# Two of five low-part tiles from VectorE to Pool, and another order of the last low products

**Profiler page.** The page is one execution under the profiler, slowest core; times in us unless marked ns, Lnnn a source line. Parts: engine busy times, 40 slices in busy tenths (PEclk is TensorE's granted clock), DMA queues, the critical chain, the costliest instruction groups (busy, mean ns, idle before and its releaser), DMA issues. The chain is left out here.

```text
span 532.3 us, 8994 instructions
## 1 busy us (share of the span) xinstructions
PE 519.1 (98%) x3355; PEld 453.6 (85%) x3355; DVE 319.0 (60%) x667; ACT 286.1 (54%) x580; POOL 35.4 (7%) x53
## 2 busy tenths in 40 slices
PE   8999999999999999999999999999999999999995
PEld 4566666658999998999999999899999999999993
DVE  4556677787557897874747484766435433354342
ACT  4677777874647785573627264665333333333340
POOL 5000000000732000000000000000002000020002
PEclk9999999999999999999999999999999999999999
DMA  5967774100779565636263522443001000010001
GB/s 117 248 169 209 199 212 154 24 1 2 248 254 333 185 210 201 215 140 238 83 233 115 204 80 79 163 141 93 1 1 59 2 0 1 0 60 0 2 0 60
DMA packets 51100, 63.01 MB, mean 118 GB/s; under 512 B 30512, under 2 KB 30544, under 8 KB 51056
## 3 DMA queue, kind: packets, MB, share of 16 engines
q1 hardware_dynamic: 48448, 57.38, 33.8%
q0 software_dynamic: 1520, 4.75, 2.4%
q10 hardware_dynamic: 1088, 0.30, 0.3%
HBM read 57.65 MB, written 4.77 MB: 117 GB/s over the span
## 5 line engine op out<-in xcount | busy, mean ns | idle before, releaser
L309 DVE TENSOR_TENSOR slot<-stage,slot 128x1024 fp32r<-128x1024 f32 x80 | 95.6, 1221 | 15.6 <-ACT slot L302 15.3
L1077 ACT ACTIVATE act_t<-ps,half 128x384 f32<-128x384 f32 x48 | 27.9, 581 | 109.1 <-PE ps L846 109.1
L302 ACT ACTIVATE slot<-stage 128x1024 fp32r<-128x1024 f32 x80 | 81.8, 1052 | 4.7 <-DMA stage<-in_moe_w_dram 3.0
L1481 DVE SCALAR_TENSOR_TENSOR act_t<-act_t 128x384 f32<-128x384 f32 x48 | 26.8, 559 | 91.3 <-ACT act_t L1077 91.3
L844 PE MATMUL ps<-y_t,slot 128*128 128x384 f32 x192 | 64.8, 338 | 0.0
L846 PE MATMUL ps<-y_t,slot 128*128 128x384 f32 x192 | 64.6, 336 | 0.0
L845 PE MATMUL ps<-y_t,slot 128*128 128x384 f32 x192 | 64.4, 336 | 0.0
L855 PE MATMUL ps<-slot,g_t 128*128 128x512 f32 x144 | 56.7, 394 | 0.7 <-DVE g_t L1474 0.7
L856 PE MATMUL ps<-slot,g_t 128*128 128x512 f32 x144 | 56.6, 393 | 0.0
L857 PE MATMUL ps<-slot,g_t 128*128 128x512 f32 x144 | 56.0, 389 | 0.0
L1034 ACT ACTIVATE hid<-ps 128x288 fp32r<-128x288 f32 (+3 forms) x64 | 24.5, 384 | 51.2 <-PE ps L786 50.9
(11 more groups left out here) (215 smaller groups left out, 1075.9 us busy)
## 6 DMA issues: line engine op xcount, KB each, us to landing
stage<-in_moe_w_dram SPq DMA_DIRECT2D x32, 1024.0 KB, 5.4
cb<-c_scratch SPq DMA_DIRECT2D x7, 576.0 KB, 4.9
stage<-in_moe_w_in_dram SPq DMA_DIRECT2D x6, 512.0 KB, 3.7
stage<-in_moe_w_out_dram SPq DMA_DIRECT2D x6, 512.0 KB, 3.6
x_sorted<-x_scratch SPq DMA_DIRECT2D x9, 258.0 KB, 4.4
q_nat<-in_q_dram SPq DMA_DIRECT2D x16, 128.0 KB, 2.6
v_nat<-in_v_dram SPq DMA_DIRECT2D x16, 128.0 KB, 2.5
cb<-c_scratch SPq DMA_DIRECT2D x14, 144.0 KB, 4.8
```

Of the source, the lines that this page charges most:

```text
L302: nc.scalar.activation(s[:, 0, at], stages[n_buf][:, at], ACT.Copy).then_inc(w_hi, 1)
L309: nc.vector.tensor_tensor(s[:, 1, at], stages[stage_of(g)[0]][:, at], s[:, 0, at].bitcast(F32), ALU.subtract).then_inc(w_lo, 1)
```

**Timings so far.**

| what | us |
|---|---|
| measured before, median of 3 runs (range) | 534.23 (533.23 to 534.36) |
| the profiled execution, own time | 534.07 |
| its span in the trace | 532.3 |
| TensorE busy | 519.1 (98% of the span) |
| VectorE, ScalarE, Pool busy | 319.0, 286.1, 35.4 |
| inverse of the gate's sum on VectorE: begins, takes | 126.19, 0.22 |
| first scaled row tile on ScalarE begins | 131.47 |
| first scatter on Pool begins | 133.07 |
| first load of sorted rows issued | 149.41 |

**Task.**

```python
x = attention(q, k, v, f)                      # (1152 tokens, 512)
expert_idx = argmax(x @ w_gate); gate_w = softmax(x @ w_gate)[expert_idx]
disp[e, pos] = x[i]                            # up to 288 tokens per expert, in order
h = maximum(disp @ w1, 0); y = h @ w2          # 8 experts, 512 -> 1024 -> 512
out[i] = gate_w[i] * y[expert_idx[i], pos[i]]  # 0 for a token over capacity
h = out @ w_in; g = where(h >= 1, h, where(h <= -1, 0, (h + 1)**2 / 4))
return g @ w_out
```

**Change tried.** Pool forms the gated rows of the second batch's tiles 5 and 6 in the buffer xr and subtracts their high parts to get the low parts; VectorE makes the low parts of tiles 7 to 9 only. ScalarE scales three row tiles instead of five ahead of expert 0's input. TensorE takes the low products of the last two tiles column block by column block.

```diff
-        ROWS_FIRST = 5
+        ROWS_FIRST = 3
+        POOL_LO = range(NT, NT + 2)
...
+        def token_rows(i):
+            b, t = divmod(i, NT)
+            return xl[:, b * HEADS:(b + 1) * HEADS, t, 0:D]
+
+        def scaled(i):
+            return xr[:, i, 0:DM].rearrange("p (h d) -> p h d", h=HEADS)
...
             pool.wait_ge(consts, 1)
+            pool.wait_ge(gates, 2)
+            for i in POOL_LO:
+                g.tensor_scalar(scaled(i), token_rows(i), small[:, 5, i:i + 1], None, ALU.mult).then_inc(sx_scaled, 1)
+            for j, i in enumerate(POOL_LO):
+                pool.wait_ge(sx_hi, i + 1)
+                pool.wait_ge(sx_scaled, j + 1)
+                g.tensor_tensor(sx(i)[:, 1].rearrange("p (h d) -> p h d", h=HEADS), scaled(i),
+                                sx(i)[:, 0].bitcast(F32).rearrange("p (h d) -> p h d", h=HEADS), ALU.subtract).then_inc(sx_side, 1)
             pool.wait_ge(r_dest, 1)
...
-                pe.wait_ge(sx_hi if part == 0 else sx_lo, i + 1)
                 if part == 0:
+                    pe.wait_ge(sx_hi, i + 1)
                     pe.wait_ge(sel_sb, i + 1)
+                elif i in POOL_LO:
+                    pe.wait_ge(sx_side, i - POOL_LO[0] + 1)
+                else:
+                    pe.wait_ge(sx_lo, i + 1 if i < NT else i + 1 - len(POOL_LO))
...
-            for part in range(2):
-                for i in range(NT, TILES):
-                    select(i, part, range(KD))
+            for i in range(NT, TILES):
+                select(i, 0, range(KD))
+            for i in range(NT, TILES - 2):
+                select(i, 1, range(KD))
+            for kk in range(KD):
+                for i in range(TILES - 2, TILES):
+                    select(i, 1, (kk,))
...
+                if i in POOL_LO:
+                    act.wait_ge(sx_side, i - POOL_LO[0] + 1)
                 A.activation(xr[:, i, 0:DM].rearrange("p (h d) -> p h d", h=HEADS), rows(i), ACT.Copy,
                              scale=small[:, 3, i:i + 1]).then_inc(xr_a, 1)
...
-            for i in range(NT, TILES):
+            for i in range(POOL_LO[-1] + 1, TILES):
                 select_lo(i, gate)
```

More of the change, by code:

```diff
@@ L198, in program @@
         e_steps, e_exp, e_onehot = sem("e_steps"), sem("e_exp"), sem("e_onehot")
-        sel_sb, sx_hi, sx_lo = sem("sel_sb"), sem("sx_hi"), sem("sx_lo")
+        sel_sb, sx_hi, sx_lo, sx_scaled, sx_side = sem("sel_sb"), sem("sx_hi"), sem("sx_lo"), sem("sx_scaled"), sem("sx_side")
         x0_ps, x0_hi, x0_lo = sem("x0_ps"), sem("x0_hi"), sem("x0_lo")
```

**Forecast.** The prediction took the chain through Pool's scatters to expert 1 as the bound: 1.2 us gained at expert 0 is given back there, sum about 0, perhaps 0.1 us from less crowding. It forecast 534.1 us, range 533.1 to 535.2.

**Effect.** New time over old: 1.0035, so close to no change.

The kernel with the change takes 535.46 us (median of 7 runs, 535.12 to 536.66), the kernel before 533.81 us (7 runs, 533.23 to 534.64): ratio 1.0035, 95% interval 1.0025 to 1.0044. The profiled execution has a span of 533.7 us, against 532.3 us.

What follows compares the result with a forecast made beforehand.

Steps and rivals of the forecast that it cites:

- The sum: Whole kernel: 1.2 us gained at expert 0, given back at expert 1, about 0, perhaps 0.1 us from less crowding.
- expert 0 start 1.2 us earlier: Expert 0's first product: two tiles off VectorE let small steps begin about 1.36 us earlier; 1.2 us counted for its start.
- the scatters not move: Pool's ten scatters: they start from the row scaling, which the change does not advance; the last lands at 149.4 us.
- the prediction counted eight: VectorE, after the second batch's five low parts: eight small steps on the sorting order follow.
- the way to a slower end: Pool's subtraction takes three times a 0.66 us copy or slows VectorE's small steps; scatters 1.2 us late, end 535.4 us.
- given back at expert 1: Expert 1's start: TensorE arrives 1.2 us earlier but waits about 1.5 us instead of 0.3 for input through the scatters.
- the scatters' chain does not move: Scatters, sorted rows, expert 1's weights: no step begins with expert 0's products; expert 1's first weight load at 166.00 us.

**Why the prediction was wrong.**

**The main cause.** Pool's two scalings and two subtractions slow VectorE's routing steps that run beside them: five compares from 1.49 to 2.70 us, a small elementwise product from 0.21 to 1.04, another small step from 0.23 to 0.42, in sum 2.2 us. With the two low parts taken off (1.32 us) VectorE's low parts still end 0.9 us late, and the kernel takes 535.46 us against 533.81. With Pool's four instructions taken out of the change, VectorE making all five low parts again and the new order kept, it took 533.95 us against 533.85; with the four added to the kernel before, and nothing taken off VectorE, 536.81 us. So the loss is Pool's running beside VectorE, not the new order of rows and columns.

**The step that failed.** The sum counted what leaves VectorE and took what remains there at its old durations. It therefore had expert 0 start 1.2 us earlier and the scatters not move; measured, expert 0 starts 1.25 us later and the first scatter 2.2 us later, since the scaling of the rows that it scatters waits for VectorE's last routing step. (Seven small steps follow the low parts in the rows of before, where the prediction counted eight; nothing hangs on it.) That Pool's instructions might slow VectorE's small steps was named as the way to a slower end, with 535.4 us, but it was held for unlikely: the forecast was 534.1 us, with a chance of 0.19 for slower. That its figure came so near is in part luck: it had the scatters 1.2 us late and that delay reach the end whole, while they were 2.2 us late, the loads behind them 0.98, and TensorE's own chain came last. It priced the subtraction, at up to three times a copy's 0.66 us, and it took 1.29; that the scalings would lengthen the compares by 1.21 us, over half of the cost, stood nowhere. In the kernel before Pool does nothing beside the routing steps, so its rows could not give the price; the chance should have been larger.

**What collides.** The kind of VectorE instruction matters. While Pool subtracted, the small steps with one operand from PSUM kept their length (0.24 and 0.23 us), and so did three reductions with one operand in SBUF (0.16, 0.21 and 0.24 us). Those that read two operands from SBUF did not: one ran from 130.18 to 131.22 us, and Pool's first subtraction, which took 1.29 us, ended at about 131.14; another ended at 132.42, the second subtraction at 132.39. The page "SBUF — State Buffer" of the Trainium skill, section "SBUF: two separate sides", says that VectorE and GpSimd share a pair of ports as an exclusive lock, held for a whole instruction, and names, among others, VectorE instructions with two SBUF inputs against a GpSimd one that reads SBUF. The subtractions in this trace agree, and memsets on Pool, which read nothing, left VectorE's low parts at 3.39 us. Beside the scalings the trace does not agree with a lock held for the whole instruction: two compares of 0.7 to 0.8 us fitted beside one scaling of 1.6 us, and two small steps with both operands in SBUF ran beside the second scaling at their old length (0.15 and 0.22 us). Why the compares grew and these did not is not shown.

**What made it 1.65 us.** Two chains meet where expert 1 begins. TensorE's own: 1.25 us late at expert 0, 0.49 us more from the half clock, less about 0.24 us that it had waited there before, gives 1.50 us, and expert 1 starts 1.51 us late without waiting. Of the 1.25 us, 0.90 is the low parts' delay; the other 0.35 arose behind them, where TensorE took the last low products at the half clock (1.89 us from the low parts' end to expert 0's first product, against 1.54 at the full clock in the kernel with the same order and without Pool's part). The other, through the scatters, delivered expert 1's input only 0.22 us earlier. So TensorE's chain came last, and not the scatters, through which the prediction had its slower end come. The fall of the clock followed a stretch in which TensorE was busy 0.87 of 2 us, waiting for low parts. Each chain delayed alone cost less: with only the scatters late (2.0 us at the first) the kernel took 534.46 us, with only expert 0's input late (0.95 us) 534.52 us, both against 533.85. Three of the eight runs of the latter took about 535.5 us, at a lower mean clock.

**What was half right.** The prediction held that an earlier expert 0 would be given back at expert 1, because its input comes through the scatters. With the two low parts left out altogether, so that Pool costs nothing, the kernel took 533.13 us against 533.83: of 1.32 us won at expert 0, TensorE lost 0.57 in a longer wait at expert 1 (0.86 us instead of 0.31) and kept 0.75. So less than half was given back. The statement that the scatters' chain does not move was too strong: the loads of the sorted rows were issued at 148.24 us, 0.76 us earlier counted from the routing steps, although the first scatter came no earlier by that count; 0.26 us of it appears with the new order of rows and columns alone (149.04 us, in a trace 0.11 us ahead). The load of expert 1's first weights, which shares the transfer engines with the scatters, was issued 1.27 us earlier there; that this is the reason was not tested.

What stays open: whether the change would still have lost time had TensorE kept its full clock; no run was made for it. The rows say that it would. Without the 0.35 and 0.49 us TensorE would have come to expert 1 earlier, but expert 1's input was ready only at 167.29 us, against 165.94 before, so an estimate from these rows is a loss of about 1.35 us instead of 1.51. One of the seven runs had a mean granted clock of 0.997, within the 0.996 to 0.999 of the later runs of the kernel before, and took 535.14 us, 1.33 more than before; a mean over the span does not show, though, what the clock did at this place.

**What to carry to other kernels.**

Work moved to an idle Pool is not free for VectorE: before moving it, list the VectorE instructions that will run beside it and ask which read two SBUF operands, or run as SBUF-to-SBUF compares, on the critical path. Move to Pool what runs beside reductions, steps that read PSUM (both kept their length here beside Pool's subtractions) or nothing urgent, or place it behind the chain. And when two chains meet with 0.3 us between them, a gain on one is given back in part (here 0.57 of 1.32 us), while a cost that hits both arrives nearly whole.

**What was not expected of the hardware.**

- A Pool scaling of 128x512 took 1.60 to 1.68 us beside VectorE's compares, longer than a Pool subtraction of the same size with two operands (1.29 us); VectorE's multiply and subtract in one takes 0.74 us.
- A small step of 0.21 us became 1.04 us beside one Pool subtraction: it ended within 0.1 us of Pool's instruction, so the length of this collision was set by Pool's instruction and not by VectorE's.
- TensorE's granted clock fell to half for about 3 us after the late low parts. Where expert 0's input alone was late and TensorE idled 1.67 us it stayed at 1.00 in the profiled execution, but three of eight runs of that kernel had a mean clock of 0.993 or 0.994 and took about 1 us longer: one kernel does not get the same clock every time.
